# Splitting the first tile's gate and value blocks around the transposes of three slots

**Profile.** One profiled execution on the slowest core, in us unless ns is written; L12 is line 12 of the kernel. 1 busy time (PEld: TensorE's weight loads), 2 busy tenths in 40 slices (PEclk: granted clock), 3 DMA queues, 4 the chain that ended last, 5 costly groups with the idle time before them and its releaser, 6 DMA issues.

```text
span 645.1 us, 11169 instructions
## 1 busy us (share of the span) xinstructions
PE 616.9 (96%) x3954; PEld 475.7 (74%) x3954; DVE 411.9 (64%) x912; ACT 327.4 (51%) x713; POOL 264.3 (41%) x366
## 2 busy tenths in 40 slices
PE   7799799999999999999999999999999999999994
PEld 5556565775765766866766766757679999999994
DVE  4999998898898997997997997902011111011110
ACT  4777865866766766766766756743110111111100
POOL 1876864464364464464553654552310110111101
PEclk9799999999999999999999999999999999999998
DMA  9999800000000000000000000000595876767501
GB/s 243 218 379 318 233 3 0 10 26 2 17 18 1 18 18 1 18 18 2 18 17 2 2 18 1 2 17 1 183 386 177 286 243 218 281 207 249 173 2 39
DMA packets 55182, 65.45 MB, mean 101 GB/s; under 512 B 32282, under 2 KB 32282, under 8 KB 55132
## 3 DMA queue, kind: packets, MB, share of 16 engines
q1 hardware_dynamic: 53388, 60.05, 29.3%
q0 software_dynamic: 1744, 4.76, 2.0%
HBM read 52.89 MB, written 12.30 MB: 101 GB/s over the span
## 4 chain that ended last, share of the span: by engine, by line
PE 91%; ACT 5%; POOL 2%; issue 2%; POOLq 0%; ACTq 0%
PE ps L561 14%; PE ps L844 11%; PE ps L830 11%; PE ps L539 7%; PE ps L545 7%; PE ps L505 7%; PE ps L540 7%; PE ps L478 6%; PE ps L489 5%; PE ps L463 4%; PE ps L576 2%; PE ps L692 1%; PE ps L855 1%; ACT pt L903 1%; POOL s_ring L1529 1%
## 5 line engine op out<-in xcount | busy, mean ns | idle before, releaser
L1529 POOL TENSOR_TENSOR s_ring<-s_ring,z_pair 128x576 f32<-128x576 f32 x72 | 100.9, 1423 | 64.7 <-ACT z_pair L1038 64.7
L1341 DVE MATCH_REPLACE8 w_top<-m,w_top 128x576 f32<-128x576 f32 x144 | 105.9, 744 | 0.0
L1335 DVE MAX8 m<-w_top 128x8 f32<-128x576 f32 x144 | 101.7, 749 | 0.0
L561 PE MATMUL ps<-wo_space,hid 128*128 128x512 f32 x216 | 100.6, 593 | 0.4 <-issue 0.4
L539 PE MATMUL ps<-w_parts,x_hi 128*128 128x512 f32 x196 | 81.7, 417 | 0.0
L540 PE MATMUL ps<-w_parts,x_hi 128*128 128x512 f32 x196 | 77.3, 395 | 0.0
L844 PE MATMUL ps<-arena,w_loads 128*128 128x168 f32 x512 | 75.8, 307 | 0.5 <-issue 0.5
L1552 POOL DMA_INDIRECT out_rows<-arena,s_ring x16 | 15.1, 944 | 147.0 <-DVE arena L1365 144.6
L830 PE MATMUL ps<-arena,w_loads 128*128 128x168 f32 x512 | 74.3, 306 | 0.6 <-ACT arena L903 0.6
L830 PEld LDWEIGHTS ps<-arena,w_loads 128*128 128x128 f32 x512 | 73.3, 190 | 0.9 <-ACT arena L903 0.9
L844 PEld LDWEIGHTS ps<-arena,w_loads 128*128 128x128 f32 x512 | 73.2, 190 | 0.6 <-issue 0.6
(11 more groups left out here) (142 smaller groups left out, 893.0 us busy)
## 6 DMA issues: line engine op xcount, KB each, us to landing
w_loads<-in_moe_w SPq DMA_DIRECT2D x16, 2048.0 KB, 9.1
dispatched_rows<-drow SPq DMA_DIRECT2D x18, 260.0 KB, 6.1
w_loads<-in_moe_w_gate SPq DMA_DIRECT2D x3, 1024.0 KB, 7.4
w_loads<-in_moe_w_val SPq DMA_DIRECT2D x3, 1024.0 KB, 9.6
wo_space<-in_moe_w_out SPq DMA_DIRECT2D x1, 3072.0 KB, 11.4
arena<-dispatched_rows SPq DMA_DIRECT2D x8, 341.2 KB
out_rows<-drow SPq DMA_DIRECT2D x9, 256.0 KB, 5.2
q_space<-in_q SPq DMA_DIRECT2D x8, 256.0 KB, 3.8
```

The lines of the kernel that those rows point to most:

```text
L561: last = mm(blk[0], hid[:, c * P:(c + 1) * P], wo_s[:, c, :], start=(c == 0), stop=(c == CF - 1))
L1335: vec.max(m8[:, 2 * (n % 2) + a, i, :], w_top[:, a, :]).then_inc(s["top_step"], 1)
L1341: vec.match_replace(w_top[:, a, :], m8[:, 2 * (n % 2) + a, i, :], w_top[:, a, :], NEG).then_inc(s["top_step"], 1)
L1529: gp.tensor_tensor(row, row, z_pair[:, a, :], ALU.subtract).then_inc(s["lowered"], 1)
```

**Timings so far.**

- median of 3 runs: 646.87 us (646.75 to 646.89)
- the profiled execution: 647.11 us
- its span: 645.1 us
- TensorE busy: 616.9 us (96%)
- VectorE busy: 411.9 us (64%)
- ScalarE busy: 327.4 us (51%)
- GpSimd busy: 264.3 us (41%)
- chain that ended last, by engine: PE 91%, ACT 5%, POOL 2%, issue 2%

**Computes.**

```python
scores = scale * np.matmul(q, k.transpose(0, 1, 3, 2))
kth = np.partition(scores, -top_k, axis=-1)[..., -top_k:-top_k + 1]
attn = softmax(np.where(scores >= kth, scores, -1000000000.0))
x = attn @ v                                   # 1152 x 512
xn = x / sqrt(mean(x * x) + 1e-06) * rms_g
g, val = xn @ w_gate, xn @ w_val               # 512 x 1536 each
x = (silu(g) * val) @ w_out
# then: top-1 routing, capacity 288, relu(x @ w1) @ w2 for each of 8 experts
```

**Patch.** Within the first tile only, five of its six blocks are cut in two: eight matmuls (high x high, low x high), and later the last four (high x low, which need the low part of the weight). Between the halves stand transposes of the probabilities, and for the last block the product with the values.

- Slot 5: gate block 0, eight matmuls of value block 0, transpose of head 0, the last four, transpose of head 1.
- Slot 6: scores, eight of gate block 1, transpose of head 0, the last four, eight of value block 1, transpose of head 1, the last four of value block 1, product with the values. Value block 1 stood at the start of slot 7.
- Slot 7: scores, eight of gate block 2, transpose of head 0, the last four, eight of value block 2, transpose of head 1, product with the values, the last four of value block 2.
- ScalarE copies the transposed probabilities of head 0 ahead of the second copy of scores in slots 5 and 7, and ahead of the query copy in slot 6; in slots 6 and 7 it copies those of head 1 and the rest ahead of the tanh.
- ScalarE makes high piece 11 in slot 7 behind the clips, not at the end of slot 6.
- GpSimd makes low piece 9 at the end of its work of slot 6, and low piece 11 directly behind low piece 10 in slot 7.

```diff
-        6: (2, GAMMA), 7: (3, GAMMA), 8: (5, ALPHA), 9: (5, GAMMA), 10: (6, GAMMA), 11: (6, GAMMA)}
+        6: (2, GAMMA), 7: (3, GAMMA), 8: (5, ALPHA), 9: (5, GAMMA), 10: (6, GAMMA), 11: (7, MARKS)}
-       6: (3, ALPHA), 7: (4, ALPHA), 8: (5, ALPHA), 9: (6, ALPHA), 10: (7, ALPHA), 11: (7, BETA)}
+       6: (3, ALPHA), 7: (4, ALPHA), 8: (5, ALPHA), 9: (6, GAMMA), 10: (7, ALPHA), 11: (7, ALPHA)}
...
+            def first_block(parts, i, bank):
+                m = 4 * i + (0 if bank is blk[1] else 2)
+                w_hi = parts[0][:, :, i * 512:(i + 1) * 512]
+                if bank is blk[1]:
+                    pe.wait_ge(s["silu_done"], i)
+                elif i > 0:
+                    pe.wait_ge(s["val_copied"], i)
+                pe.wait_ge(s["w_hi_set"], high_ready(m + 1))
+                pe.wait_ge(s["x_hi_set"], CD)
+                for c in range(CD):
+                    mm(bank, x_hi[:, c * P:(c + 1) * P], w_hi[:, c, :], start=(c == 0), stop=False)
+                pe.wait_ge(s["t_free"], use["xn", 0] + 1)
+                for c in range(CD):
+                    mm(bank, x_lo[:, c * P:(c + 1) * P], w_hi[:, c, :], start=False, stop=False)
+
+            def first_block_end(parts, i, bank):
+                m = 4 * i + (0 if bank is blk[1] else 2)
+                w_lo = parts[1][:, :, i * 512:(i + 1) * 512]
+                pe.wait_ge(s["w_lo_set"], LOW_ORDER.index(m + 1) + 1)
+                for c in range(CD):
+                    last = mm(bank, x_hi[:, c * P:(c + 1) * P], w_lo[:, c, :], start=False, stop=(c == CD - 1))
+                last.then_inc(s["blk_full"], 1)
...
# TensorE, slot 5
                         dense(n, BETA)
+                        if t == 0:
+                            first_block((wv_hi, wv_lo), 0, blk[0])
                         if probs:
                             turn_probs(g, 0)
+                        if t == 0:
+                            first_block_end((wv_hi, wv_lo), 0, blk[0])
...
# TensorE, slots 6 and 7 (early is 1 and 2)
                     if early:
-                        dense(n, BETA)
+                        first_block((wg_hi, wg_lo), early, blk[1])
                     if probs:
                         turn_probs(g, 0)
+                    if early:
+                        first_block_end((wg_hi, wg_lo), early, blk[1])
+                        first_block((wv_hi, wv_lo), early, blk[0])
...
                     if around is not None:
                         gate_low(around, 1)
+                    if early == 1:
+                        first_block_end((wv_hi, wv_lo), 1, blk[0])
...
                     values(g)
+                    if n == FIRST + 1:
+                        first_block_end((wv_hi, wv_lo), 2, blk[0])
...
# ScalarE, slot 5
-                    if here and t > 0:
+                    if here:
                         turned_probs(g, 0)
                     if n + 1 < NG:
                         score_rows(n + 1, 1)
-                    if here and t == 0:
-                        turned_probs(g, 0)
...
# ScalarE, slots 6 and 7
+                    for m in pieces(HIGH, n, MARKS):
+                        split_weights(m)
...
+                    around = here and (n == FIRST + 1 or due(n, BETA, G[1]) is not None)
+                    if n == FIRST + 1:
+                        turned_probs(g, 0)
                     if n + 1 < NG:
                         score_rows(n + 1, 1)
-                    around = here and n > FIRST + 1 and due(n, BETA, G[1]) is not None
-                    if around:
+                    if around and n != FIRST + 1:
                         turned_probs(g, 0)
```

More of the change, by code:

```diff
@@ L35 @@
 FIRST = 6
-ALPHA, BETA, GAMMA = 0, 1, 2
+ALPHA, BETA, GAMMA, MARKS = 0, 1, 2, 3
 START = (4, 2, 1)
@@ L513, in ffn_block @@
                 w_hi, w_lo = [w[:, :, i * 512:(i + 1) * 512] for w in parts]
-                m = 4 * i + (0 if bank is blk[1] else 2)
-                if t == 0 and m == 0:
+                if t == 0:
                     pe.wait_ge(s["w_lo_set"], LOW_ORDER.index(1) + 1)
[L517 to L530, removed]
                 block_high(t, w_hi, w_lo, bank)
@@ L653, in dense @@
                     t = due(n, at, V[i])
-                    if t is not None and t + i > 0:
+                    if t is not None and t > 0:
                         if i > 0:
@@ L674, in dense @@
                     t = due(n, at, G[i])
-                    if t is not None:
-                        if t * 3 + i > 0:
+                    if t is not None and (t > 0 or i == 0):
+                        if t > 0:
                             pe.wait_ge(s["silu_done"], t * 3 + i)
@@ L680, in dense @@
                         ffn_block(t, (wg_hi, wg_lo), i, blk[1])
-                        if t + i == 0:
-                            ffn_block(t, (wv_hi, wv_lo), i, blk[0])
                 t = due(n, at, LOGITS)
@@ L758, in _ @@
                         bridge(EARLY[g > 0])
-                    early = n in (FIRST, FIRST + 1)
+                    early = n - FIRST + 1 if n in (FIRST, FIRST + 1) else None
                     if early:
-                        dense(n, BETA)
+                        first_block((wg_hi, wg_lo), early, blk[1])
                     if probs:
                         turn_probs(g, 0)
+                    if early:
+                        first_block_end((wg_hi, wg_lo), early, blk[1])
+                        first_block((wv_hi, wv_lo), early, blk[0])
                     if g == HP - 1:
```

**Forecast.** The prediction took TensorE's chain to bound the kernel: of 4.9 us of its waits in the touched slots, 2.5 us stay and 2.4 us are gained, giving 644.5 us, with a range of 643.4 to 646.2 us.

**After the run.** Run time stayed within half a per cent, down by 0.22%.

| | before | after | ratio, 95% interval |
|---|---|---|---|
| beside each other, 15 runs each | 646.82 us | 645.43 us | 0.9978 (0.997 to 0.9987) |
| the whole change again, 9 runs, with the halves below | 647.05 us (33 runs) | 645.15 us | 0.9968 (0.9957 to 0.9979) |
| span of the profiled execution | 645.1 us | 643.5 us | |

The kernel became faster by 1.4 us in the first comparison and by 1.9 us in the second.

A forecast was written before the change was run, and what follows sets the result against it.

The forecast's parts named there:

- That a gain before 95 us reaches the end: From about 95 us on, TensorE works almost without a gap, so whatever it gains before that should reach the end.
- Slot 5, 0.7 us: Slot 5: four matmuls cover the wait for the first copy and ScalarE copies sooner, some 0.7 us gained.
- Slot 6, about as late as before but with value block 1 done: Slot 6: value block 1, 2.9 us of work, fills the 1.4 us wait; the slot ends about as late as before.
- Its 2.4 us: Slots 5 to 7: the total gain counted, the 4.9 us of TensorE's waits less 2.5 us left standing.
- What is handed back in slot 7, 1.2 us: Slot 7: about 1.2 us lost again, through head 0's exponential and a wait before the product with the values.
- the exponential of head 0: Slot 7: it hangs on ScalarE and GpSimd; named for the about 1.2 us handed back, no size of its own.
- a wait before the product with the values: Slot 7: the product still waits some 0.8 us for the last two copies, with value block 2's end behind it.
- a late value block 2: Slot 7: it delays the output product; part of the contrary case of about 647.3 us.
- a way to the other side: Contrary case: GpSimd or VectorE holds back clips and exponentials, gaps only swap, value block 2 is late; about 647.3 us.
- The 4.9 us of waits: TensorE's waits, given for 62 to 95 us: 2.9 us before transposes, 1.4 before value products, 0.6 before scores.
- 2.5 had been reckoned: Of the 4.9 us of TensorE's waits, 2.5 us were expected to stay.
- VectorE and GpSimd hold nothing back: VectorE, busy until 100 us, isn't what TensorE waits for: 5.4 us of room before slot 8's clips; GpSimd delays only in the contrary case.

**Why the prediction was right in its direction, and too large in its size.**

**The cause.** The kernel became 1.4 us faster (646.82 to 645.43 us, ratio 0.9978, 0.997 to 0.9987), and 1.9 us in a repetition, because the waits of TensorE before transposes of the probabilities, 2.9 us in slots 5 to 7, are filled with matmuls that stood elsewhere, while other waits of TensorE grow by 1.7 us and the overlap of transposes with the matmuls now behind them gives 0.7 us. From the last matmuls of the first gate block to the first output product TensorE needed 31.56 us before and 29.66 to 29.81 us after. With TensorE's new order alone the kernel took 647.22 us (ratio 1.0005, 0.999 to 1.0021), with ScalarE's new order and the new tables alone 646.22 us (0.9984, 0.9975 to 0.9992), with both 645.15 us. So neither half is the cause by itself; most of the gain is made by the two together.

**That a gain before 95 us reaches the end: right.** From the first output product to the end of the span it is 549.5 us before and 549.7 us after, and 549.5 to 549.8 us in the six kernels tried. TensorE's idle time there is the same 13.6 to 13.7 us in both traces, so nothing gives the gain back.

**Slot 5, 0.7 us: right.** The product with the values came at 69.91 us instead of 70.66 us. With slot 5 alone put back to its old order the kernel took 645.85 us, 0.7 us more than with the whole change beside it (intervals that overlap a little), and in the traces the stretch from the first gate block to the first output product was 0.8 us longer.

**Slot 6, about as late as before but with value block 1 done: right, but not by its gaps alone.** Its product with the values started at 80.53 us, against 80.46 us before. From slot 5's product to this one it took 10.62 us in place of 9.80, so that the 0.75 us gained in slot 5 is spent here and is part of what pays for the block. Read by the clock, the steps of the prediction give the block's 2.9 us less the 1.2 us handed back in slot 7, 1.7 us, which is near the measured 1.8 to 1.9 us. Its 2.4 us are what comes out when slot 5's 0.7 us are added to that once more. The prediction doesn't write this sum out; it counts by the waits that are left, as the next two steps do.

**What is handed back in slot 7, 1.2 us: the step that failed, by its terms and, counted in waits, its size.** The prediction named the exponential of head 0, which hangs on ScalarE and GpSimd, and a wait before the product with the values. The transposes of head 0 did not wait at all; the product with the values did wait, 0.74 us as said. But two waits were not in the sum; a late value block 2 had been named only as a way to the other side. The scores of slot 7 need the bank that the copy of slot 6's product frees. Value block 1 stood just there and covered the copy; taken away, it left a wait of 0.85 us. And the output product, which needs value block 2 copied out, now waits 0.39 us for it, as that block is the last thing before it. 0.85, 0.74 and 0.39 us are 2.0 us in place of 1.2, 0.8 us more than foreseen.

**The 4.9 us of waits: somewhat too large.** They were read over 50 to 130 us. Between 62 and 96 us it is 2.9, 1.0 and 0.6 us, 4.5 us in all; 0.4 us lay outside the slots that the change touches. After, 1.5, 1.4 and 0.4 us stand there, 3.3 us, where 2.5 had been reckoned. The waits thus account for 1.2 us only. The prediction missed in the other direction too: TensorE's busy time for the same work fell by 0.7 us (27.08 to 26.37 us), because the four transposes of head 0 in each slot, which counted 0.60 us ahead of a wait, now have matmuls 0.36 us behind their start. That closes the sum: 2.4 us, less 0.8 and 0.4, plus 0.7, is the 1.9 us by which the stretch became shorter. That the total came within a microsecond is in part luck, as these misses offset one another.

**VectorE and GpSimd hold nothing back: right.** The thresholds used in slot 8 ended at 90.12 us (88.70 and 1.42 us) and their clips started at 93.75 us, 3.6 us of room still. GpSimd's two low parts in a row took 4.75 us from 85.96 us on, and its next work for the clips came at 92.03 us, sooner than the 92.74 us of before.

**Why TensorE's order alone gives nothing.** With ScalarE's old order, two high parts of weights (2.17 us) stood before the copy that frees the scores' bank, and the scores waited 1.89 us, 1.0 us more than in the whole change; another 0.5 us was lost in slot 5, where the transposes of head 1 waited 0.61 us for a copy, and 0.2 us in slot 7. With the change only one of the two high parts stays there (1.14 us). That its move makes up the 1.0 us fits the rows, but no run moved it alone.

**The 0.85 us that was overlooked.** With the last four matmuls of value block 1 put behind the product with the values the idle time before the scores vanished, but they started only 0.1 to 0.25 us sooner: they still came 0.25 us after the end of ScalarE's copy, which stood behind its other work. From slot 5's product to the output product it was 23.64 us, against 23.89 us with the whole change. With ScalarE's other high part moved away too, the copy came 0.5 us sooner, but then the four matmuls themselves held the scores, and it was 23.56 us. The times, 645.12 and 645.01 us, don't tell these kernels from the whole change with its 645.15 us; how much of the 0.85 us either step could give back in time stays open.

**What to carry to other kernels.**

When work is moved into a wait, look at what it covered where it stood: a block between a product and the next user of its bank hides the copy between them, and the wait that comes into view is subtracted from the gain. Move the other engine's copies with it: here the new matmul order alone took 647.22 us, no less than the 647.05 us of before, until ScalarE served the freed bank and the transposes first. The Trainium skill, "Perfetto Trace Analysis", "Optimization Strategy", advises finding the gaps on the engine that limits and what ends each; this case's trace agrees: the waits named by it, filled, gave the gain. Sum such gaps in the slots that are touched (4.5 us here) and not around them (4.9 us).

**What the runs showed that was not expected.**

The executions of all kernels vary by more than the change is worth, and the traces show one place: ahead of slot 5. The first scores of the kernel, eight matmuls, took 1.24 us in the repetition of the whole change and 2.29 us where slot 5 was as before (timeline, one fence each):

```profile
8.20 1.24 PE L478 MATMUL ps<-arena,q_cols 64*128 64x288 f32 x8 [0.56 <-ACT q_cols L956]
```

```profile
8.95 2.29 PE L478 MATMUL ps<-arena,q_cols 64*128 64x288 f32 x8 [0.35 <-ACT q_cols L955]
```

VectorE's first search began at 10.17 and 11.96 us. From 20 to 64 us VectorE is busy 43.78 us of 44 in the first and throughout in the second, so it can make up little of such a delay, and the stretch compared above began 1.3 us later (64.16 and 65.44 us). The kernel with high piece 10 moved shows the same, 2.29 us there and 64.92 us at the entry. The granted clock stands at 1.00 from 8 to 12 us in all of these traces, so the column doesn't explain the longer matmuls; what does is open. The times of the runs contain this part; the stretches compared above begin behind it.
